# Tiles in a two-layer mixture of experts: 60 a layer, 11 of them of two 128-row blocks, in place of 63 whole ones

**Profiler page.** The page is one execution under the profiler, slowest core; times in us unless marked ns, Lnnn a source line. Parts: engine busy times, 40 slices in busy tenths (PEclk is TensorE's granted clock), DMA queues, the critical chain, the costliest instruction groups (busy, mean ns, idle before and its releaser), DMA issues.

```text
span 1334.0 us, 38270 instructions
## 1 busy us (share of the span) xinstructions
PE 1205.3 (90%) x13162; PEld 1082.7 (81%) x13162; DVE 869.6 (65%) x2322; ACT 638.0 (48%) x1126; POOL 449.3 (34%) x480
## 2 busy tenths in 40 slices
PE   3787753499999999999999999999999999999998
PEld 2677642388888888889999989888999899999997
DVE  2899997169999999987777787633434343333332
ACT  2777772145555655555444444333333333333433
POOL 1277878213343343422222223322222222222222
PEclk9766765699999999999999999999999999999999
DMA  8399876736956686635222247367342244262220
GB/s 235 93 284 302 270 237 213 180 88 146 266 139 156 160 250 174 160 104 148 66 56 56 51 106 157 75 166 175 81 107 55 58 105 114 59 162 55 55 53 17
DMA packets 237529, 181.20 MB, mean 136 GB/s; under 512 B 183264, under 2 KB 215676, under 8 KB 233891
## 3 DMA queue, kind: packets, MB, share of 16 engines
q1 hardware_dynamic: 209760, 114.76, 35.2%
q0 software_dynamic: 26096, 64.50, 15.8%
q10 hardware_dynamic: 1618, 1.26, 0.4%
HBM read 79.36 MB, written 70.80 MB: 113 GB/s over the span
## 4 chain that ended last, share of the span: by engine, by line
PE 56%; DVE 22%; issue 10%; SPq 3%; ACT 3%; DMA 3%; POOL 2%; DVEq 1%; ACTq 0%; POOLq 0%
PE bank L795 55%; DVE am L1025 3%; DVE hl L1218 2%; DVE split L1109 1%; PE bank L800 1%; POOL rows L534 1%; DVE wam L1094 1%; DVE wam L1096 1%; DVE xsl L1029 1%; ACT rowt L646 1%; DVE split L1112 1%; DMA wslot<-image 1%; DMA stage<-in_moe_w 1%; DVE rowt L1034 1%; DVE wslot L1136 1%
## 5 line engine op out<-in xcount | busy, mean ns | idle before, releaser
L795 PE MATMUL bank<-xT,wslot 128*128 128x256 f16 (+1 forms) x5040 | 595.9, 273 | 43.2 <-DMA xT<-rows 37.0
L1218 DVE SCALAR_TENSOR_TENSOR hl<-bank,hh 128x512 f16<-128x512 f32 x504 | 347.9, 690 | 362.2 <-ACT hh L736 356.8
L795 PE MATMUL bank<-wslot,hh 128*128 128x192 f16 x4032 | 540.4, 246 | 0.0
L736 ACT ACTIVATE hh<-bank 128x512 f16<-128x512 f32 x504 | 300.7, 597 | 499.5 <-PE bank L795 491.3
L795 PEld LDWEIGHTS bank<-xT,wslot 128*128 128x128 f16 (+1 forms) x5040 | 420.4, 97 | 114.9 <-DMA xT<-rows 37.1
L795 PE MATMUL bank<-wslot,hl 128*128 128x192 f16 x2016 | 495.9, 246 | 0.0
L795 PEld LDWEIGHTS bank<-wslot,hh 128*128 128x128 f16 x4032 | 361.2, 98 | 28.1 <-issue 19.6
L615 POOL DMA_INDIRECT out_tokens<-y,idxt x126 | 123.1, 977 | 369.9 <-ACT y L748 323.0
L556 POOL DMA_INDIRECT rows<-rowt,idxp x126 | 133.7, 1061 | 337.9 <-PE bank L795 209.6
L795 PEld LDWEIGHTS bank<-wslot,hl 128*128 128x128 f16 x2016 | 197.2, 98 | 0.0
L534 POOL DMA_INDIRECT rows<-rowab,idxa x96 | 109.6, 1142 | 42.7 <-issue 40.9
(11 more groups left out here) (145 smaller groups left out, 864.2 us busy)
## 6 DMA issues: line engine op xcount, KB each, us to landing
wslot<-image SPq DMA_DIRECT2D x20, 1024.0 KB, 5.4
wslot<-image SPq DMA_DIRECT2D x20, 768.0 KB
image<-split POOLq DMA_DIRECT2D x18, 512.0 KB
image<-split SPq DMA_DIRECT2D x8, 1024.0 KB, 4.3
image<-split POOLq DMA_DIRECT2D x9, 768.0 KB
xw<-in_x SPq DMA_DIRECT2D x4, 1536.0 KB
stage<-in_moe_w SPq DMA_DIRECT2D x8, 768.0 KB
image<-split SPq DMA_DIRECT2D x8, 768.0 KB, 6.3
```

The source lines that it names most:

```text
L736: nc.scalar.activation(hh[:, c, :], bank[c][:, :], ACT.Relu).then_inc(hh_out, 1)
L795: return nc.tensor.matmul(o, a, b_, start=start, stop=stop, skip_group_check=True)
L1218: V.scalar_tensor_tensor(hl[:, c, :], bank[c][:, :], 0.0, hh[:, c, :], ALU.max, ALU.subtract).then_inc(hl_out, 1)
```

**Timings so far.**

- time, median of 3: 1336.72 us (1335.89 to 1340.09)
- profiled execution: time, span: 1335.62 us, 1334.0 us
- busy share of the span: TensorE 90%, its weight loads 81%, VectorE 65%, ScalarE 48%, GpSimd 34%
- matmuls: 13162, of them 5040 of 256 columns and 6048 of 192 in the tiles
- first tile's hidden values to last tile's: 252.9 us to 1323.9 us

**Computes.**

```python
t = x with a causal 7-tap filter per head applied along the sequence (softmax of the taps), 14336 tokens x 192
for layer in (1, 2):                 # D = 192, F = 1024, E = 8 experts, top-1
    logits = t @ w_gate
    e = argmax(logits); g = softmax(logits)[e]
    if layer == 2: g = g * sigmoid(t @ w_output_gate)[e]
    t = g * (relu(t @ w1[e]) @ w2[e])          # float32, token by token with its own expert
out = t
```

**Modification.** A layer has 49 whole tiles and 11 mixed ones, 60 in all. The first 49 whole tiles of a layer's list are taken as before; what then remains of each expert's rows is cut into blocks of 128 rows, and two blocks, each with its own expert, make a mixed tile. The mixed tile is the third of each four in the last eleven groups of four of a layer. Its two blocks have weight slots of their own (2 and 3, in memory that the preparation has left), each loaded if the expert differs from that of the block before it in that slot: slot 2 is asked for two tiles ahead, slot 3 one tile ahead. In `hidden` each matmul of 256 columns becomes two of 128 with different weights, also for the low-order part, which isn't shown. Block 2m and block 2m + 1 of the list make mixed tile m (`bidx`). The table is made in more pieces. The padding of `rows0` is stored after the first tiles rather than before them, and SyncE waits for the scatters itself.

```diff
-NT = N // T + E - 1
+WHOLE = N // T - (E - 1)
+MIXED = (N // P + E - 1 - J * WHOLE + 1) // 2
+NT = WHOLE + MIXED
 GT = 2 * NT
-EARLY = 11
-STAGES = ((0, 0, NT), (1, NT, EARLY), (1, NT + EARLY, NT - EARLY))
+EARLY = 12
+MIDDLE = WHOLE - EARLY
 QUADS = NT // 4
-PAIRS = (NT + 1) // 2
+MIXQ = QUADS - MIXED
+PAIRS = NT // 2
...
+        wslots = [wslot[:, 0, :], wslot[:, 1, :], split[:, 1, :], stage[:, 1, :].bitcast(f16)]
...
+            def load_blocks(i, x, l):
+                load_rows(blk[0:1, 1, 0, bass.ds(i, 1)], 0, P, x, l, x_loaded[x], meta_loaded[x])
+                load_rows(blk[0:1, 1, 1, bass.ds(i, 1)], 1, P, x, l, x2_loaded, meta2_loaded)
...
+            def block_expert(i, a):
+                return sp.value_load(blk[0:1, 0, a, bass.ds(i, 1)], min_val=0, max_val=E - 1)
+
+            def load_w_part(e, l, slot, part):
                 cols = (slice(0, W2H), slice(W2H, WCOL))[part]
-                sp.dma_start(wslot[:, s, cols], images[l][bass.ds(e + l, 1), :, cols].rearrange("e p c -> (e p) c")).then_inc(w_loaded[part][s], 16)
-
-            def loads(g, k, s, v, i, prep, l):
+                sp.dma_start(wslots[slot][:, cols], images[l][bass.ds(e + l, 1), :, cols].rearrange("e p c -> (e p) c")).then_inc(w_loaded[part][slot], 16)
+
+            def load_next(e, had, l, slot, part):
+                if had is None:
+                    load_w_part(e, l, slot, part)
+                else:
+                    with sp.If(e != had):
+                        load_w_part(e, l, slot, part)
+                    with sp.Else():
+                        sp.sem_inc(w_loaded[part][slot], 16)
...
+            def loads(g, k, s, v, i, prep, l, mix):
 
                 last = g if isinstance(g, int) else 0
                 other = isinstance(g, int) and NT <= g + 1 < NT + 2
-                ahead = layer_of(g + 1, l)
-
-                def load_next(e, had, part):
-                    if other:
-                        load_w_part(e, ahead, 1 - s, part)
-                    else:
-                        with sp.If(e != had):
-                            load_w_part(e, ahead, 1 - s, part)
-                        with sp.Else():
-                            sp.sem_inc(w_loaded[part][1 - s], 16)
-
-                weights = late(g, 1) and last + 1 < GT
-                e = had = None
+                c, ahead = 2 * v + s, layer_of(g + 1, l)
+                head_of_mixed = isinstance(g, int) and i % QUADS == MIXQ
+                needs = []
                 if late(g, 1):
                     sp.wait_ge(h_done, g * NP)
-                if weights:
                     sp.sem_inc(store_turn, 1)
-                    e = expert(g + 1)
-                    had = None if other else expert(g - 1)
-                    load_next(e, had, 0)
+                    if last + 1 < GT and not (mix and c == 1):
+                        needs.append((expert(g + 1), None if other else expert(g - 1), ahead, 1 - s))
+                for need in needs:
+                    load_next(*need, 0)
                 if last + 2 < GT:
                     if late(g, 1):
                         sp.wait_ge(meta_out, g)
-                    load_x(g + 2, (2 * v + s + 2) % XS, layer_of(g + 2, l))
-                if weights:
+                    if mix and c == 0:
+                        load_blocks(i, 2, l)
+                    else:
+                        load_x(g + 2, (c + 2) % XS, layer_of(g + 2, l))
+                if mix and c < 2:
+                    needs.append((block_expert(i, c), None if head_of_mixed else block_expert(i - 1, c), l, 2 + c))
+                    load_next(*needs[-1], 0)
+                if needs:
                     sp.wait_ge(y_done, g)
                     sp.sem_inc(store_turn, 1)
-                    load_next(e, had, 1)
-
-            sp.wait_ge(pads_ready, 1)
-            for e in range(E // 2):
-                store_pad(sp, 0, e)
+                for need in needs:
+                    load_next(*need, 1)
...
+            def numbers(dst, n, step, base):
+                return nc.gpsimd.iota(dst, [[step, n]], base=base, channel_multiplier=0, allow_small_or_imprecise_dtypes=True)
+
+            for g0, n, tail in ((0, 4 * MIXQ, MIXED), (NT, EARLY, 0), (NT + EARLY, 4 * MIXQ - EARLY, MIXED)):
+                even, odd = n // 2 + tail, n // 2
+                if n:
+                    numbers(tidx[:, g0:g0 + n:2], n // 2, 1, 0)
+                    numbers(tidx[:, g0 + 1:g0 + n:2], n // 2, 1, even)
+                for c in range(4 if tail else 0):
+                    numbers(tidx[:, g0 + n + c:g0 + n + 4 * tail:4], tail, 2 if c % 2 else 1, even + odd + c // 2 if c % 2 else n // 2)
+            for j in range(2):
+                numbers(bidx[:, j * MIXED:(j + 1) * MIXED], MIXED, 2, j)
...
-            for i in range(2 * SLOTS):
-                pool.wait_ge(scat_a[i], 8 * G * len(range(i // 2, STEPS, SLOTS)))
-            nc.gpsimd.memset(onesf[0:1, 0:1], 1.0).then_inc(routed, 1)
...
-            act.wait_ge(pads_ready, 1)
-            for e in range(E // 2, E):
-                store_pad(act, 0, e)
...
+            def slots_of(s, v, mix):
+
+                return (2, 3) if two_blocks(s, v, mix) else (s, s)
+
+            def columns(slots):
+
+                return ((0, T, slots[0]),) if slots[0] == slots[1] else ((0, P, slots[0]), (P, P, slots[1]))
+
...
+            def weights_there(part, slots, whole, blocks):
+
+                if slots[0] == slots[1]:
+                    pe.wait_ge(w_loaded[part][slots[0]], whole * 16)
+                else:
+                    for slot in slots:
+                        pe.wait_ge(w_loaded[part][slot], blocks * 16)
...
-                    wcol = lambda w: wslot[:, s, w * F + f0:w * F + f0 + P]
-                    o = bank[c][:, u * T:(u + 1) * T]
                     for n, (w, xc) in enumerate(((0, 0), (0, 2), (1, 1), (2, 0))):
-                        last = mm(o, wcol(w), xT[:, x, xc, :], c == 0 and u == 0 and n == 0, n == 3)
+                        for r0, rn, slot in columns(slots):
+                            last = mm(bank[c][:, u * T + r0:u * T + r0 + rn], wslots[slot][:, w * F + f0:w * F + f0 + P],
+                                      xT[:, x, xc, r0:r0 + rn], c == 0 and u == 0 and n == 0 and r0 == 0, n == 3)
...
+            WHOLE0 = (0, 0, NT, T, True, WHOLE)
+            REST0 = (0, MIXQ, 2 * MIXED, P, False, 0)
+            EARLY1 = (1, NT, EARLY, T, True, EARLY)
+            MIDDLE1 = (1, NT + EARLY, NT - EARLY, T, False, MIDDLE)
+            REST1 = (1, QUADS + MIXQ, 2 * MIXED, P, False, 0)
```

More of the change, by code:

```diff
@@ L165, in build @@
         took = sb("took", [P, E], f32)
+        offr = sb("offr", [P, E + 1], f32)
         start = sb("start", [P, 1], f32)
@@ L238, in build @@
         table_ready = sem("table_ready")
-        routed = sem("routed")
         token_ready = sem("token_ready")
-        w_loaded = [[sem(f"w{part + 1}_loaded{i}") for i in range(2)] for part in range(2)]
+        w_loaded = [[sem(f"w{part + 1}_loaded{i}") for i in range(4)] for part in range(2)]
         x_loaded = [sem(f"x_loaded{i}") for i in range(XS)]
         meta_loaded = [sem(f"meta_loaded{i}") for i in range(XS)]
+        x2_loaded = sem("x2_loaded")
+        meta2_loaded = sem("meta2_loaded")
         meta_out = sem("meta_out")
@@ L280, in in_order, with two_blocks, blocks_upto, whole_upto @@
                 one(body, g)
-            for lo, hi, prep in LOOPS[0]:
+            for lo, hi, prep, mix in LOOPS[0]:
                 with eng.Fori(lo, hi) as i:
-                    quad(body, i, prep, 0)
+                    quad(body, i, prep, 0, mix)
             for g in MID:
                 one(body, g)
-            for lo, hi, prep in LOOPS[1]:
+            for lo, hi, prep, mix in LOOPS[1]:
                 with eng.Fori(lo, hi) as i:
-                    quad(body, i, prep, 1)
+                    quad(body, i, prep, 1, mix)
             for g in TAIL:
                 one(body, g)
+        def two_blocks(s, v, mix):
+            return mix and v == 1 and s == 0
+        def blocks_upto(s, v, i, l, mix):
+            if not mix:
+                return l * MIXED
+            return i - (1 + l) * MIXQ + v
+        def whole_upto(k, s, i, l, mix):
+            if s:
+                return k + 1
+            return i + 1 + (1 + l) * MIXQ if mix else k + 1 - l * MIXED
         def routes(g, s, l):
@@ L390, in _, with load_rows @@
                 sp.dma_start(rows[l][E * CAP:ROWS, :].rearrange("(p j) c -> p j c", j=J), padrow[:, :, :]).then_inc(dump_stored, 16)
-            def load_x(g, x, l):
[L393 to L397, removed]
+            def load_rows(row, a, n, x, l, loaded, meta):
+                r0 = sp.value_load(row, min_val=0, max_val=ROWS - n)
+                here = slice(a * P, a * P + n)
+                tile_rows = rows[l][bass.ds(r0, n), :]
+                sp.dma_start_transpose(xT[:, x, 0:3, here], tile_rows.bitcast(f16)[:, 0:3 * P]).then_inc(loaded, 16)
```

(214 more changed lines are left out.)

103 lines of the change are left out of this document (53 added, 50 removed).

**After the run.** The kernel now needs 5.8% more time.

| | before | after |
|---|---|---|
| time, median of 8 runs | 1338.33 us (1335.89 to 1340.85) | 1416.06 us (1410.69 to 1419.64) |
| after / before | | 1.0581, 95% interval 1.0559 to 1.0603 |
| profiled execution: time, span | 1335.62 us, 1334.0 us | 1415.88 us, 1414.4 us |
| TensorE busy | 90% | 83% |
| mean granted clock of TensorE | 0.94 | 0.905 |

What follows compares the result with a forecast made beforehand. TensorE, itself bound by streamed columns, was taken to bound the tile loop. 1336.7 - 50 (fewer tiles) + 6 (narrower matmuls) + 14 (late weights) - 1 (pad stores) = 1306 us, range 1290 to 1326.

Steps and rivals of the forecast that it cites:

- Six tiles fewer are worth 50 us: Tile loop, both layers: three tiles fewer per layer, at 8.62 us in the first and 8.08 in the second, save 50 us.
- A mixed tile's 128-column matmuls cost 6 us in all: TensorE, 22 mixed tiles: 80 matmuls of 128 columns replace 40 of 256, 3 ns more each, about 6 us.
- The strongest way to slower: Mixed tiles: each 128-column matmul held by its weight load at 98 ns, 79 us, ending near 1379 us; slower given 0.06.
- the 53 of the prediction: TensorE: half of a 256-column matmul as streamed takes 53 ns, against 56 for a 128-column transpose with its own weight load.
- The second block's weights are late by 0.5 to 2 us, seven times a layer: 14 us: Mixed tiles' second slot: asked for one tile ahead, seven reloads a layer each 0.5 to 2 us late, about 14 us.
- the prediction's 9 us from the tile's start to the landing: Second block's weights: behind a row load's issues and value loads, 5.4 us from issue, landing about 9 us after that tile begins.
- Neighbouring blocks walk through the experts in both slots: Mixed tiles' slots: neighbouring blocks pass through all experts in both, estimated at seven reloads a layer in the second block's slot.

**Why the prediction was wrong.**

The prediction was 1306 us, faster with a chance of 0.91; the kernel took 1416.06 us, 1.058 of before. The main cause: TensorE waits 11 times, 100 us in all, for the weights of a mixed tile's second block, which SyncE asks for too late; and TensorE's clock is at half speed after each wait, some 22 us more. Asking for the weights of both blocks a group of four tiles earlier, with the same tiles and the same loads, brought the kernel to 1327.0 us.

- **Six tiles fewer are worth 50 us.** Right, as near as the runs tell. With the mixed tiles' weights asked for early and loaded once a layer (which leaves out most of the weights that the mixed tiles need, and prices their reloads), TensorE's waits were nearly those of before and the kernel took 1302.4 us (1299.7 to 1308.7). The time of before, less 50 us, with the mixed tiles, the waits and the clock as traced, gives 1299.0.

- **A mixed tile's 128-column matmuls cost 6 us in all.** Right in kind, and still less: a mixed tile takes 8.19 us against 8.10 for a whole one, 2 us for 22. The strongest way to slower, that each would be held by its weight load at 98 ns, did not happen: in the trace after, 128-column matmuls with weights of their own follow each other at 55 to 56 ns, and 256-column ones at 109, so that half of one takes 54.5 and not the 53 of the prediction. The Trainium skill, in "TensorE: Matmul & The Clock Gate", section "Back-to-back issue gap", gives about 81 ns for a sustained stream of weight loads and matmuls of 128 columns. The trace differs from that, and decides; it agrees with the 134 cycles that the same section gives for an isolated one.

- **The second block's weights are late by 0.5 to 2 us, seven times a layer: 14 us.** This is the step that failed. The mechanism was named and the count was near (11 reloads in the two layers, not 14), but each wait was 9.1 us on average, 100 us in all. Four things were off. First, the prediction let SyncE begin on the group's second tile when TensorE did. In the trace it was still busy for the first: at 1028.6 us it began, the mixed tile's two blocks of rows took 3.9 us each of issuing, because three issues per load are paid per block and not per tile, and it was done at 1041.0, 3.6 us after TensorE had begun the second tile. Second, from there it took 6.5 us to the request, where the prediction's 9 us from the tile's start to the landing leave 3.6 beside the load: a row load with the reading of its first row took 4.2 us, and the two experts and the rest some 2. The request went out at 1047.5, 18.9 us after SyncE had begun the group, where TensorE needs 16.2 us for two tiles, and the weights landed 15.0 us after the second tile's start. Third, in the first layer the load took 7.5 to 10.3 us, not 5.4, at a time when the preparation of the second layer's weights moves data too; in the second 4.9 to 5.6. No run parts this share from the late request. Fourth, nothing was counted for the clock.

- That the place in the queue is the main cause, and not a slow load, was shown three ways. With the second block's weights asked for ahead of one row load, which is some 4 us of issuing, each wait fell by 3.7 us on average, and the kernel took 1375.5 us. With both blocks' weights asked for a group earlier, no wait for them was left (1327.0 us). And with the blocks paired from the two halves of the list, TensorE waited 15 times, 17.3 us in all, for SyncE merely to count up for weights that were already there.

- **Neighbouring blocks walk through the experts in both slots.** Right in kind (5 and 6 reloads of the second block's slot in the two layers, not seven each), and it is what makes the late request expensive here. With the blocks paired from the two halves of the list, that slot is loaded twice in place of 11 times and the kernel took 1342.8 us, 1.0025 of before (1.0013 to 1.0037). So of the 78 us lost some 73 hang on the pairing, yet even with the better pairing the waits (38 us more than before), the half-speed work (12 us) and the dearer tiles (2 us) use up the 50 us that six tiles fewer give.

- **The reloads themselves were not priced.** With the requests made early they cost 25 us: 1327.0 us with 23 loads of the mixed tiles' slots against 1302.4 us with 4. They are felt mostly as rows of the first layer that land late (one took 16.2 us from issue to landing), where a mixed tile with both slots to reload asks for 3.67 MB ahead of them.

- **The clock, left out of the prediction.** In the second layer, around one such wait, the granted clock was 0.80 over a wait of 7 us, 0.50 for the first 3.5 us of work behind it, 0.86 in the next 2 us and then 1.00. The Trainium skill's page "TensorE: Matmul & The Clock Gate", section "What's actually happening", says that the clock is halved when the engine has been idle and released when it has been busy; the trace agrees, with its levels at 0.50 and 1.00. A wait on the engine that sets the time is dearer than its length: 9.1 us of standing cost 11.1 us here. Shorter waits saved none of it: with the second block's weights asked for ahead of a row load, the 11 waits were 5.3 us on average, yet the half-speed work behind them lost 23.7 us, against 21.6; over one wait of 4.3 us the clock stayed at 1.00 and fell to 0.50 as TensorE began again.

**What to carry to other kernels.**

When a loop's transfers are all asked for by one engine, add up that engine's issuing time over the whole group in which a request stands, from the first thing it does, and set that against the compute time ahead of the use: here each load was late by where its request stood in the queue more than by its own length. Splitting one load into two pays its issuing twice even if the bytes stay the same. A buffer's reload belongs right behind its last use, not just ahead of the next one; where the transfers then pile up, the loads behind them become the next wait, as the late rows did here. And a wait of the engine that sets the time is to be counted with the half-speed work behind it, 2.0 us per wait in this kernel.

**What was not expected of the hardware.**

SyncE takes as long to issue a transposing load of 128 rows as one of 256: 1.22 and 1.14 us for a block's two, 1.27 and 1.14 us for a whole tile's. Matmuls of 128 columns with alternating weights ran at 55 to 56 ns each, where those of 256 columns follow each other at 109. With the requests made a group earlier, a row load behind two slots' weights took up to 16.2 us to land in the first layer, where before the same transfer's median was 2.6 and the longest 5.4 us. And shorter waits of TensorE, 5.3 us in place of 9.1, left no less work at half speed behind them (23.7 us lost to it in place of 21.6).
